# Separate buffers and loads for the state rows of the row reads

### Which function is being tuned?

```python
# x: (8, 8, 512, 64), state: (8, 8, 32, 64)
scores  = scale * x @ state.T        # softmax over the 32 state rows
xread   = softmax(scores) @ state    # "row reads"
scores2 = scale * state @ x.T        # softmax over the 512 tokens
sread   = softmax(scores2) @ x       # "column reads"
rows = concatenate([xread, sread], axis=2)   # to (8 * 544, 512) rows
# then y = gate * relu(rows @ w1[e]) @ w2[e], and a dense layer w_in, w_out
```

### Which lines change?

The pair of buffers `for_reads` becomes two pairs, `xtok` and `bd`, and the one load per group becomes two. The state rows' load waits for the row reads of two groups ago (`pe_xr`) and stands ahead of the next loads in SyncE's order; the tokens' load still waits for the column reads of two groups ago (`pe_sr`). On TensorE the row reads wait for the state rows and the column reads for the tokens. The bytes are the same.

```diff
-        for_reads = [a(TPB * QC + QW) for _ in range(2)]
-        xtok = [v[:, 0:TPB * QC].rearrange("p (t c) -> p t c", t=TPB) for v in for_reads]
-        bd = [v[:, TPB * QC:] for v in for_reads]
+        xtok = [a(TPB, QC) for _ in range(2)]
+        bd = [a(QW) for _ in range(2)]
...
+            def load_state(b, q, ahead=0):
+
+                wait_count(sp, pe_xr, 2 * b + (2 * ahead + q - 1))
+                sp.dma_start(bd[q][:, 0:QO],
+                             xv_in[ahead:][bass.ds(b, 1), q:q + 1, :, TPB * QC:].rearrange("a c p n -> (a c p) n"))\
+                  .then_inc(bd_loaded[q], 16)
+
             def load_values(b, q, ahead=0):
 
                 wait_count(sp, pe_sr, 2 * b + (2 * ahead + q - 1))
-                sp.dma_start(for_reads[q][:, 0:TPB * QC + QO],
-                             xv_in[ahead:][bass.ds(b, 1), q:q + 1].rearrange("a c p n -> (a c p) n"))\
+                sp.dma_start(xtok[q].rearrange("p t c -> p (t c)"),
+                             xv_in[ahead:][bass.ds(b, 1), q:q + 1, :, 0:TPB * QC].rearrange("a c p n -> (a c p) n"))\
                   .then_inc(b_loaded[q], 16)
...
             load_scores(0, 0)
+            load_state(0, 0)
             load_scores(0, 1)
+            load_state(0, 1)
             load_values(0, 0)
             load_scores(1, 0)
 
             def step(b, ahead):
+                if ahead:
+                    load_state(b, 1, ahead)
                 load_scores(b, 1, ahead + 1)
                 load_values(b, 1, ahead)
                 if ahead:
                     store_state(b, 1, ahead - 1)
                 store_x(b, 0, ahead)
+                load_state(b, 0, ahead + 1)
                 load_scores(b, 0, ahead + 2)
                 load_values(b, 0, ahead + 1)
                 store_state(b, 0, ahead)
                 store_x(b, 1, ahead)
...
             def row_reads(b, q):
-                pe.wait_ge(b_loaded[q], 16 * b + 16)
+                pe.wait_ge(bd_loaded[q], 16 * b + 16)
                 pe.wait_ge(e1t_copied, g + 1)
...
             def col_reads(b, q):
+                pe.wait_ge(b_loaded[q], 16 * b + 16)
                 pe.wait_ge(e2t_copied, g + 1)
```

More of the change, by code:

```diff
@@ L226, in program @@
         b_loaded = [sem(f"b_loaded{i}") for i in range(2)]
+        bd_loaded = [sem(f"bd_loaded{i}") for i in range(2)]
         pe_st, pe_se, pe_sn = sem("pe_st"), sem("pe_se"), sem("pe_sn")
@@ L351, in _ @@
                 step(b, 1)
+            load_state(B - 2, 1)
             load_scores(B - 1, 1)
@@ L355, in _ @@
             store_x(B - 2, 0)
+            load_state(B - 1, 0)
             load_values(B - 1, 0)
@@ L358, in _ @@
             store_x(B - 2, 1)
+            load_state(B - 1, 1)
             load_values(B - 1, 1)
```

### What does the profiler show before the change?

One profiled execution on the slowest core, in us unless ns is written; L12 is line 12 of the kernel. 1 busy time (PEld: TensorE's weight loads), 2 busy tenths in 40 slices (PEclk: granted clock), 3 DMA queues, 4 the chain that ended last, 5 costly groups with the idle time before them and its releaser, 6 DMA issues.

```text
span 1381.3 us, 20500 instructions
## 1 busy us (share of the span) xinstructions
PE 1326.6 (96%) x6726; PEld 1092.9 (79%) x6727; DVE 544.5 (39%) x995; ACT 301.2 (22%) x623; POOL 418.2 (30%) x337
## 2 busy tenths in 40 slices
PE   7884999999999999979999999999999999999998
PEld 5663888888888888857888888888888888888887
DVE  6887122222222221244444444434444344444343
ACT  5672222122221221231121111211212112121111
POOL 3331764774883426765020020200201102001010
PEclk9996999999999999989999999999999999999999
DMA  7991778633553324441010010100100101001000
GB/s 266 328 325 43 254 223 272 191 97 125 181 182 116 106 99 139 154 155 62 1 61 0 1 61 0 50 11 0 61 0 24 37 0 61 0 0 46 1 31 16
DMA packets 59918, 130.52 MB, mean 94 GB/s; under 512 B 10640, under 2 KB 18896, under 8 KB 59888
## 3 DMA queue, kind: packets, MB, share of 16 engines
q1 hardware_dynamic: 36176, 72.33, 15.3%
q0 software_dynamic: 12000, 36.55, 8.5%
q10 hardware_dynamic: 11712, 21.24, 5.0%
HBM read 91.24 MB, written 38.85 MB: 94 GB/s over the span
## 4 chain that ended last, share of the span: by engine, by line
PE 91%; DMA 4%; DVE 3%; issue 1%; ACT 1%; SPq 0%; DVEq 0%; ACTq 0%
PE PS L838 27%; PE PS L848 27%; PE PS L715 15%; PE PS L746 15%; DMA work<-in_x_reads 4%; PE PS L739 3%; PE PS L703 1%; PE PS L819 1%; PE PS L592 1%; PE PS L550 1%; DVE work L1137 0%; DVE work L1276 0%; DMA work<-x_rows,slot_token 0%; DVE operands L1318 0%; PE PS L603 0%
## 5 line engine op out<-in xcount | busy, mean ns | idle before, releaser
L848 PE MATMUL PS<-weights,operands 128*128 128x512 f32 x1632 | 395.8, 390 | 1.4 <-DVE work L1347 1.2
L838 PE MATMUL PS<-operands,weights 128*128 128x512 f32 (+1 forms) x1728 | 395.7, 379 | 0.0
L838 PEld LDWEIGHTS PS<-operands,weights 128*128 128x128 f32 x1728 | 315.0, 189 | 61.8
L848 PEld LDWEIGHTS PS<-weights,operands 128*128 128x128 f32 x1632 | 304.0, 188 | 64.0 <-DVE work L1347 1.6
L516 POOL DMA_INDIRECT out<-work,sorted_words x32 | 31.4, 982 | 626.7 <-ACT work L1048 619.4
L1345 DVE TENSOR_SCALAR work<-PS 128x512 f32<-128x512 f32 (+1 forms) x144 | 95.3, 662 | 310.2 <-PE PS L838 310.2
L1042 ACT ACTIVATE operands<-work 128x512 fp32r<-128x512 f32 (+1 forms) x144 | 87.7, 609 | 590.4 <-DVE work L1347 590.4
L715 PE MATMUL PS<-weights,operands 128*128 x888 | 212.3, 395 | 1.1 <-DVE operands L1307 1.1
L746 PE MATMUL PS<-weights,operands 128*128 x888 | 212.1, 394 | 0.8 <-DVE operands L1318 0.8
L715 PEld LDWEIGHTS PS<-weights,operands 128*128 128x128 f32 x888 | 164.0, 188 | 34.9 <-issue 1.4
L746 PEld LDWEIGHTS PS<-weights,operands 128*128 128x128 f32 x888 | 164.0, 188 | 34.4 <-issue 1.1
(11 more groups left out here) (174 smaller groups left out, 793.9 us busy)
## 6 DMA issues: line engine op xcount, KB each, us to landing
raw_weights<-in_w SPq DMA_DIRECT2D x24, 512.0 KB, 3.5
work<-in_w SPq DMA_DIRECT2D x24, 512.0 KB, 3.5
y_slots<-work ACTq DMA_DIRECT2D x41, 256.0 KB, 2.2
x_slots<-work SPq DMA_DIRECT2D x39, 256.0 KB, 4.0
work<-x_slots ACTq DMA_DIRECT2D x39, 256.0 KB, 2.7
work<-in_x_reads SPq DMA_DIRECT2D x16, 577.0 KB, 6.5
work<-in_x_scores SPq DMA_DIRECT2D x16, 576.0 KB, 5.6
raw_weights<-in_w POOLq DMA_DIRECT2D x16, 512.0 KB, 4.8
```

Of the source, the lines that this page charges most:

```text
L838: mm = pe.matmul(PS[:, up_bank(s, f), 0:n], W[:, c0:c0 + P], y[k][:, 0:n], start=(k == 0 and y is yTh and w == W1H), stop=(k == KD - 1 and ...
L848: return pe.matmul(PS[:, 4 + t, :], g[f % 2][:, t * P:(t + 1) * P], W[:, c0:c0 + DM], start=(f == 0 and g is gh and w == W2H), stop=(f == ...
```

### How fast was the old version?

| what | value |
| --- | --- |
| median of 3 runs | 1383.95 us |
| profiled execution: its own time, its span | 1383.01 us, 1381.3 us |
| busy PE / PEld / DVE / ACT / POOL over the span | 96% / 79% / 39% / 22% / 30% |
| first, and last, row reads (L592) | 16.3 us, 103.6 us |
| tokens and state rows for reads (`in_x_reads`), 577 KB each | x16, median 6.5 us to landing |
| loads for scores (`in_x_scores`), 576 KB each | x16, median 5.6 us |
| `store_x`, 512 KB each | x16, median 4.3 us |
| DMA packets in the first 160 us | 20719, of them 4998 under 512 B |

### Did it help?

The edit hardly moved the run time (-0.43%).

| | before | after |
| --- | --- | --- |
| median of 10 runs each | 1384.01 us (1380.41 to 1386.74) | 1377.57 us (1375.64 to 1381.5) |
| profiled execution: its own time, its span | 1383.01, 1381.3 us | 1376.61, 1374.9 us |
| first, last start of the row reads | 16.30, 102.64 us | 16.63, 97.44 us |
| rows gathered for the expert layer | 136.07 us | 131.26 us |
| first product of the dense layer | 616.40 us | 611.70 us |

The ratio after to before is 0.9957 (95% interval 0.9944 to 0.9971): 6.0 us faster, 4.0 to 7.8. Each trace is one execution. In them the last row reads start 5.2 us earlier (102.64 and 97.44 us; the 103.6 us of the table before is the last single matmul of that group): 5.5 us are gained between the first and the last row reads, 0.3 us are lost ahead of the first. From there to the dense layer the lead is nearly handed on (4.7 us at its first product).

What follows compares the result with a forecast made beforehand. The prediction took attention to be bound by waits for the row reads' load and by full DMA engines, later stages by matmuls. Its sum, 2 + 2 + 1.2 - 1, gave about 4 us faster, 1380 us, range 1374.5 to 1385.

Steps and rivals of the forecast that it cites:

- The DMA engines are full as well: Attention stage: besides the chain of waits, DMA share is 1.00 or more in most stretches, at 333 to 367 GB/s.
- 2 us of idle time: Attention stage: idle DMA time to be won lies mainly in the stretch at a share of 0.80, 2 us.
- 2 us of better rate: Attention stage: perhaps 2 us more come from a DMA rate nearer 367 than 333 GB/s.
- Ahead of 1.1 MB in the queue, some 3 us sooner: Row reads: their small load lands some 3 us sooner at 340 GB/s, above the longest wait of 2.6 us.
- mostly hidden: Column reads: only they need the tokens, after the next scores and a turn, so the tokens' landing is mostly hidden.
- More packets and issues, 1 us lost: Attention stage loads: 2,048 more packets of 520 bytes and 16 more SyncE issues of about half a microsecond lose 1 us.
- At the end the last row reads no longer stand between the last load and the last column reads, 1.2 us: End of attention: the last row reads, 1.29 us, no longer separate last load and last column reads; 1.2 us gained.

### Why was the prediction right, and where its terms were off?

**The main cause.** Before the change TensorE stood in front of the row reads for the one large load of its group, nine times and 10.3 us in all, although the row reads take only its state rows. With these loaded by themselves, ahead in SyncE's queue, it stands there 0.8 us. With the two loads kept and the row reads made to wait for both again, the kernel took 1386.06 us: 8.7 us (1.002 less 0.9957 of 1384, an estimate good to some 3 us by the two intervals) hang on that wait; in the single traces the last row reads start 5.2 us later with it. By the medians about 2.8 us of the 8.7 were paid for sixteen more issues; some 6 us are left, 1384.01 to 1377.57 us.

**The forecast: 4 us faster, 1380 us, between 1374.5 and 1385.** It measured 1377.57 us. Direction and mechanism were right: the row reads no longer wait for the large load. But the sum was closer than its terms. It had 2 + 2 + 1.2 us gained and 1 us lost; measured were 8.7 us gained and 2.8 us lost, both too small in the forecast, so that the misses partly made up for each other, and that is luck. The forecast was also a cautious one: it gave "faster by over 0.3%" and "within 0.3%" the same chance, 0.45, and its range held the time before as well. Measured was 0.43% faster.

**"The DMA engines are full as well", so that only 2 us of idle time and 2 us of better rate could be had: mis-sized.** The prediction read a DMA share of 1.00 and 333 to 367 GB/s as a ceiling near. From 20 to 90 us the rate was 333 GB/s at a share of 0.96 before, 353 at 1.01 after, and 377 at 1.04 when ScalarE issued the state loads; with the two loads kept and the old wait put back it was 332 at 0.99. So it was the wait that held the rate down. These terms gave 4 us; the wait put back alone showed 8.7.

**"Ahead of 1.1 MB in the queue, some 3 us sooner", and the tokens "mostly hidden": right.** After the change the state rows land 5.8 us (median) from their issue and the tokens 7.5 us from theirs, which is about 1.4 us later: 3.1 us apart. With the state load issued behind the tokens' load the row reads waited 10.3 us again, and between the scores' and the tokens' load 5.7 us. The column reads waited 1.6 us in all for the tokens.

**"More packets and issues, 1 us lost": probably too low.** With the old wait put back they cost 2.8 us against the kernel before, but the interval, 0.4 to 5.1, does not exclude 1 us. What further issues cost is clearer: with each state load cut in two by partitions, the same packets and sixteen issues more, the kernel took 1385.36 us, 0.45 us for each added issue; cut in two by columns, with 2,048 packets more as well, 1382.66 us, 0.29 us for each. So the issues cost, and the packets do not show. SyncE issues everything in order, and its eight issues took 5.2 us in a group without a pause, where TensorE needs 4.95, so an issue ahead of the scores' load puts that load off, and 3.2 us of the old wait came back as waits for the scores. The prediction put all sixteen at less than 1 us, as if SyncE had time to spare. The Trainium skill, "DMA: Bandwidth & Descriptors", section "Issuing engines are not separate DMA queues", says that issuing from several engines saves only the sequencer's time to start a DMA, which is usually small beside the DMA. Here that time was what counted: with the same loads issued by ScalarE the waits for the scores fell from 3.2 to 1.0 us, the last row reads started at 92.13 instead of 97.44 us, and the kernel took 1373.27 us (five runs, 0.9934 of before, 0.9903 to 0.9964, which overlaps with the 0.9957 of the change). That the loads then have a queue of their own was not tested apart.

**"At the end the last row reads no longer stand between the last load and the last column reads, 1.2 us": wrong.** From the start of the last row reads to the first matmul of the routing it is 3.45 us in both traces (102.64 to 106.09, 97.44 to 100.89): the end of the stage hangs on the row reads, through VectorE, and not on the last column reads. Only the wait in front of them, 0.43 us, went away.

**What was missing: the clock.** One wait of 2.60 us before the change was followed by a slower TensorE. By stretch (granted clock third from the end):

```profile
50.00:51.00 1.00, 0.00 (x0) 0.00 (x0) 0.38 (x1) 0.87 (x4) 0.00 (x0) 1.00 0.95 300
51.00:52.00 1.00, 0.56 (x6) 0.56 (x8) 0.00 (x0) 0.44 (x3) 0.00 (x0) 0.87 0.92 367
52.00:53.00 1.00, 1.00 (x12) 1.00 (x10) 0.00 (x0) 0.00 (x0) 0.00 (x0) 0.50 1.07 411
53.00:54.00 1.00, 1.00 (x8) 0.45 (x6) 0.34 (x2) 0.00 (x0) 0.18 (x1) 0.50 0.62 224
54.00:55.00 1.00, 1.00 (x4) 0.24 (x2) 0.96 (x3) 0.00 (x0) 1.00 (x2) 0.50 0.13 37
55.00:56.00 1.00, 1.00 (x12) 0.62 (x10) 0.95 (x4) 0.00 (x0) 0.92 (x2) 0.93 0.55 179
```

At 0.50 (1.2 instead of 2.4 GHz) the row reads took 2.07 us instead of 1.26 and the scores 1.91 instead of 1.08, 1.6 us together. The DMA share fell to 0.13 behind it, for SyncE's next issue, the store of these late row reads, stands ahead of the next loads in its order (start us, us):

```profile
49.48 2.15 SPq L330 DMA_DIRECT2D x_rows<-work  x4
55.59 0.39 SPq L324 DMA_DIRECT2D x_rows<-work  x1
```

From 51.63 to 55.59 us SyncE issued nothing. So the idle stretch that the prediction counted as 2 us of free DMA time came of the wait and of the slow row reads behind it, and after the change the clock from 20 to 90 us is at 1.00 throughout.

### What carries over to other kernels?

When one load serves two consumers, look at which of them is on the path and what part it reads; if that is the small part, give it a buffer and a load of its own and put it ahead of the large loads in the queue, for a wait split without the place gained nothing that could be told from before. Then count the issues of the engine that starts the transfers, as one counts the work of any engine: where they fill its time per group, each further one costs nearly its own length (here some 0.3 to 0.45 us), and an engine with time to spare should issue it. And don't take a DMA share of 1.00 for a ceiling; look whether GB/s can still rise.

### What did the runs show of the hardware?

- A DMA share of 0.96 to 1.04 went with rates from 322 to 377 GB/s over the same 70 us, in kernels with nearly the same loads in that stage. Here a share near 1 did not mean that the rate was at its end.
- Halving 2,048 packets of 520 bytes to 4,096 of 260 cost nothing that the timing shows beyond the sixteen issues; the issue of a state load on SyncE took 0.37 to 0.69 us, and a further one cost 0.45 us of kernel time (by partitions) or 0.29 us (by columns) where SyncE was nearly full.
- In the stage from 20 to 90 us the granted clock fell after waits of 2.60 us (before), 2.53 us (state load behind the tokens) and 2.44 us (halves by columns), and did not after one of 1.88 us (wait put back). Near the end of the stage it fell after a wait of 2.31 us (state load between) and did not after one of 2.01 us (wait put back). The Trainium skill, "TensorE: Matmul & The Clock Gate", section "What's actually happening", says that the gate follows how busy TensorE has lately been; the traces agree.
